# Mixture of experts: the hidden rows turned by VectorE in 32 x 32 squares instead of by TensorE, and nine gather buffers instead of four

## What was changed

Each group of 512 hidden columns is turned by VectorE straight from layer 1's accumulator into `wide[0]`. An instruction transposes four 32 x 32 squares, read from 32 partitions and written to the 32 partitions that the squares belong to; 16 instructions do 512 columns. The relu now sits in ScalarE's copy and in VectorE's subtraction. `h_sb` and the semaphore `m_relu` are gone, and the order of work on TensorE, VectorE and ScalarE is a little different. There are nine gather buffers, and the memory of the feed-forward layer's buffers is laid out anew.

```diff
-GB = 4
+GB = 9
+SQ = 32
+NQ = P // SQ
...
             def expert_step(t, last=False):
                 layer1(t)
-                slot = pe.value_load(tile_slot[0:1, bass.ds(t - 1, 1)], min_val=0, max_val=1)
-                layer2(t - 1, 0, slot, first=isinstance(t, int) and t == 1)
-                turn_h(t, 0)
                 if not last:
                     turn_x(t + 1)
-                layer2(t - 1, 1, slot)
-                turn_h(t, 1)
+                slot = pe.value_load(tile_slot[0:1, bass.ds(t - 1, 1)], min_val=0, max_val=1)
+                layer2(t - 1, slot, first=isinstance(t, int) and t == 1)
...
+            def turn_h(t, j, first=False):
+                dve.wait_ge(m_h, 2 * t + j + 1)
+                if not first:
+                    dve.wait_ge(m_hlo, 2 * t - 1 + j)
+                for i in range(NQ):
+                    for q in range(NQ):
+                        ins = nc.vector.transpose(
+                            wide[0][SQ * q:SQ * (q + 1), j, :].rearrange("p (c n b) -> p c n b", c=4, n=NQ)[:, :, i],
+                            bank[j][SQ * i:SQ * (i + 1), :].rearrange("p (c n b) -> p c n b", c=4, n=NQ)[:, :, q])
+                ins.then_inc(m_hturned, 1)
...
-                nc.vector.tensor_tensor(hT[:, 1, cs, :], wide[0][:, half, :].rearrange("p (c i) -> p c i", c=4),
-                                        hT[:, 0, cs, :].bitcast(F32), ALU.subtract).then_inc(m_hlo, 1)
+                nc.vector.scalar_tensor_tensor(out=hT[:, 1, cs, :], in0=wide[0][:, half, :].rearrange("p (c i) -> p c i", c=4),
+                                               scalar=0.0, in1=hT[:, 0, cs, :].bitcast(F32),
+                                               op0=ALU.max, op1=ALU.subtract).then_inc(m_hlo, 1)
...
             def expert_step(t, first=False, last=False):
-                for j in range(2):
-                    dve.wait_ge(m_h, 2 * t + j + 1)
-                    if not first:
-                        dve.wait_ge(m_hturned, 2 * t - 1 + j)
-                    nc.vector.tensor_scalar(h_sb[:, 512 * j:512 * (j + 1)], bank[j][:], 0.0, None,
-                                            ALU.max).then_inc(m_relu, 1)
-                rest_h(t, 0)
+                turn_h(t, 0, first)
                 if not last:
                     rest_x(t + 1)
+                turn_h(t, 1, first)
+                rest_h(t, 0)
                 rest_h(t, 1)
...
-                nc.scalar.copy(hT[:, 0, 4 * half:4 * half + 4, :],
-                               wide[0][:, half, :].rearrange("p (c i) -> p c i", c=4)).then_inc(m_hhi, 1)
+                nc.scalar.activation(hT[:, 0, 4 * half:4 * half + 4, :],
+                                     wide[0][:, half, :].rearrange("p (c i) -> p c i", c=4), ACT.Relu).then_inc(m_hhi, 1)
...
             def expert_step(m, u, first=False):
                 t = GB * m + u
                 last = t if isinstance(t, int) else 0
-                lead_h(t, 0)
                 if last < MT - 1:
                     lead_x(t + 1)
                 if last < MT - 2:
                     fetch(t + 2, m + (u + 2) // GB, (u + 2) % GB)
                 if not first:
                     store_y(t - 1)
+                lead_h(t, 0)
                 lead_h(t, 1)
```

More of the change, by code:

```diff
@@ L123, in build @@
         early.close()
-        REST = GB * ROW + 4 * GN + GT * D + 2 * D
+        REST = 9 * D + 4 * GN
         rest = sb("rest", [P, REST])
@@ L170, in build @@
         aval = part(TT * MT).bitcast(FP16).rearrange("p (s a) -> p s a", s=2 * TT)
+        at[0] = max(at[0], GB * ROW + D)
         cand_room = part(MT * (E - 1))
@@ L176, in build @@
         xg = later(D)
-        h_sb = later(F)
         y_sb = later(D)
         assert at[0] <= REST, at[0]
[L182 to L186, removed]
+        at[0] = 0
+        ya = [later(D) for _ in range(GT)]
+        yb = [later(D) for _ in range(GT)]
         sg = [later(GN) for _ in range(2)]
         h2 = [later(GN) for _ in range(2)]
-        out_sb = [later(D)] + out_late
-        assert at[0] <= GB * ROW + F + 2 * D, at[0]
+        out_sb = [later(D) for _ in range(GT)]
+        assert at[0] <= REST, at[0]
         tcmp = cand_room[0:1, 0:MT * (E - 1)].rearrange("p (t e) -> p t e", t=MT)
@@ L264, in build @@
         m_h = sem("m_h")
-        m_relu = sem("m_relu")
         m_hturned = sem("m_hturned")
@@ L475, in _ @@
             ps_y, ps_x = bank[2], bank[3]
-            ps_ht = wide[0]
             def split3(dst, lhs, c, w_hi_at, w_lo_at, first, last):
@@ L509, in layer1 @@
                     if not first:
-                        pe.wait_ge(m_relu, 2 * t - 1 + j)
+                        pe.wait_ge(m_hturned, 2 * t - 1 + j)
                     for c in range(DC):
@@ L514, in layer1, with layer2 @@
                     mm.then_inc(m_h, 1)
-            def layer2(t, half, slot, first=False):
-                if half == 0 and not first:
+            def layer2(t, slot, first=False):
+                if not first:
                     pe.wait_ge(m_ycopied, t)
[L519 to L527, removed]
-                if not first:
[L529 to L533, removed]
+                for half in range(2):
+                    pe.wait_ge(m_hlo, 2 * t + half + 1)
+                    for c in range(4 * half, 4 * half + 4):
+                        a = slot * (2 * EW) + (ROOM + D * F // P + c * D)
+                        mm = split3(ps_y[:], hT, c, wslice(a), wslice(a + EW), c == 0, c == HC - 1)
+                mm.then_inc(m_y, 1)
             def expert_step(t, last=False):
                 layer1(t)
-                slot = pe.value_load(tile_slot[0:1, bass.ds(t - 1, 1)], min_val=0, max_val=1)
-                layer2(t - 1, 0, slot, first=isinstance(t, int) and t == 1)
-                turn_h(t, 0)
                 if not last:
                     turn_x(t + 1)
-                layer2(t - 1, 1, slot)
-                turn_h(t, 1)
+                slot = pe.value_load(tile_slot[0:1, bass.ds(t - 1, 1)], min_val=0, max_val=1)
+                layer2(t - 1, slot, first=isinstance(t, int) and t == 1)
             pe.wait_ge(r_tables, 1)
@@ L547, in _ @@
             layer1(0, first=True)
-            turn_h(0, 0, first=True)
             turn_x(1)
-            turn_h(0, 1, first=True)
             expert_step(1)
@@ L555, in _ @@
             slot = pe.value_load(tile_slot[0:1, MT - 1:MT], min_val=0, max_val=1)
-            layer2(MT - 1, 0, slot)
-            layer2(MT - 1, 1, slot)
+            layer2(MT - 1, slot)
             before = E * (EW // CH)
```

## The computation

```python
N, D, E, F = (2304, 512, 8, 1024)
logits = x @ w_gate
noise_scale = np.log1p(np.exp(x @ w_noise))
noisy_logits = logits + noise_scale * noise
top2 = np.argpartition(-noisy_logits, 2, axis=1)[:, :2]
...
for e in range(E):
    for k in range(2):
        mask = top2[:, k] == e
        h = np.maximum(x[mask] @ w1[e], 0.0)
        out[mask] += top2_w[mask, k, None] * (h @ w2[e])
```

## Where the time went without the edit

| | |
|---|---|
| time, median of 3 runs | 1194.18 us (1191.57 to 1205.56) |
| the profiled execution | 1193.81 us, span 1192.2 us |
| busy: TensorE, VectorE, ScalarE, GpSimd | 1124.6, 409.6, 294.0, 483.3 us |
| first gather of GpSimd starts, last ends | 152.57, 250.89 us |
| share of the DMA engines, 200 to 240 us | 0.86, 262 GB/s |
| TensorE's granted clock, 200 to 280, 280 to 320, 320 to 712 us | 1.00, 0.83, 1.00 |

### One profiled run, no edit

The page is one execution under the profiler, slowest core; times in us unless marked ns, Lnnn a source line. Parts: engine busy times, 40 slices in busy tenths (PEclk is TensorE's granted clock), DMA queues, the critical chain, the costliest instruction groups (busy, mean ns, idle before and its releaser), DMA issues.

```text
span 1192.2 us, 19341 instructions
## 1 busy us (share of the span) xinstructions
PE 1124.6 (94%) x6316; PEld 980.6 (82%) x6317; DVE 409.6 (34%) x699; ACT 294.0 (25%) x675; POOL 483.3 (41%) x335
## 2 busy tenths in 40 slices
PE   6999169995999999999999998999999999999998
PEld 5998158884888888888888878999999999999997
DVE  5887532221222222222222224332332423323322
ACT  5888102111112111111121112221121211211211
POOL 6882143368574838392968318610010010100000
PEclk9999579998999999999999999999999999999999
DMA  8998268874242424242434222220020020200000
GB/s 253 305 305 238 80 206 266 279 207 134 78 138 83 130 74 143 82 134 77 141 119 127 89 87 80 89 60 21 1 80 0 8 71 0 79 0 0 27 1 27
DMA packets 61965, 128.74 MB, mean 108 GB/s; under 512 B 12368, under 2 KB 20560, under 8 KB 61936
## 3 DMA queue, kind: packets, MB, share of 16 engines
q0 software_dynamic: 18128, 64.42, 18.7%
q1 hardware_dynamic: 31568, 41.65, 10.5%
q10 hardware_dynamic: 12240, 22.29, 5.6%
HBM read 94.21 MB, written 34.11 MB: 108 GB/s over the span
## 4 chain that ended last, share of the span: by engine, by line
PE 83%; DMA 9%; POOL 4%; DVE 2%; issue 1%; ACT 1%; SPq 0%; POOLq 0%; ACTq 0%; DVEq 0%
PE bank L480 11%; PE bank L482 11%; PE bank L481 11%; PE bank L584 4%; PE bank L586 4%; PE bank L585 4%; PE wide L584 4%; PE wide L586 4%; PE wide L585 4%; DMA rest<-xrows,ids 4%; DMA xsort<-rest 3%; PE wide L602 3%; PE wide L603 3%; PE wide L442 3%; PE wide L604 3%; PE wide L531 2%
## 5 line engine op out<-in xcount | busy, mean ns | idle before, releaser
L1001 POOL TENSOR_TENSOR wts<-stage,cfs 128x1024 fp32r<-128x1024 f32 x82 | 156.0, 1903 | 130.5 <-PE bank L482 119.1
L1003 POOL TENSOR_TENSOR wts<-stage,wts 128x1024 fp32r<-128x1024 f32 x82 | 196.5, 2397 | 6.4
L480 PE MATMUL bank<-wts,xin 128*128 x344 | 142.1, 413 | 14.9 <-POOL wts L1003 12.0
L773 DVE TENSOR_TENSOR hid<-wide,hid 128x512 fp32r<-128x512 f32 x86 | 59.4, 691 | 268.4 <-ACT hid L905 268.4
L480 PE MATMUL bank<-wts,hid 128*128 x344 | 140.3, 408 | 0.3 <-ACT rest L914 0.3
L905 ACT CAST hid<-wide 128x512 fp32r<-128x512 f32 x86 | 50.5, 587 | 365.4 <-PE wide L531 340.8
L481 PE MATMUL bank<-wts,xin 128*128 x344 | 138.2, 402 | 0.0
L482 PE MATMUL bank<-wts,xin 128*128 x344 | 138.2, 402 | 0.0
L482 PE MATMUL bank<-wts,hid 128*128 x344 | 136.6, 397 | 0.0
L481 PE MATMUL bank<-wts,hid 128*128 x344 | 135.8, 395 | 0.0
L1078 POOL DMA_INDIRECT rest<-ysort,posi x36 | 34.3, 954 | 249.8 <-PE bank L567 240.1
(11 more groups left out here) (124 smaller groups left out, 1879.0 us busy)
## 6 DMA issues: line engine op xcount, KB each, us to landing
stage<-wexp POOLq DMA_DIRECT2D x64, 512.0 KB, 4.1
xsort<-rest SPq DMA_DIRECT2D x43, 256.0 KB, 4.1
ysort<-rest ACTq DMA_DIRECT2D x43, 256.0 KB, 2.0
rest<-xsort ACTq DMA_DIRECT2D x42, 256.0 KB, 3.2
stage<-wffn POOLq DMA_DIRECT2D x18, 512.0 KB, 4.0
arena<-vt SPq DMA_DIRECT2D x24, 260.0 KB, 4.8
arena<-kt SPq DMA_DIRECT2D x24, 256.0 KB, 3.6
arena<-qt SPq DMA_DIRECT2D x24, 192.0 KB, 4.6
```

What stands on the lines that cost most here:

```text
L480: pe.matmul(dst, lhs[:, 0, c, :], w_hi_at, start=first, stop=False)
L773: nc.vector.tensor_tensor(hT[:, 1, cs, :], wide[0][:, half, :].rearrange("p (c i) -> p c i", c=4), hT[:, 0, cs, :].bitcast(F32), ALU.subtr ...
L1001: nc.gpsimd.tensor_tensor(hi, stage[u][:], cvec(K_ONE, 1).to_broadcast([P, CH]), ALU.mult).then_inc(w_hi, 1)
L1003: nc.gpsimd.tensor_tensor(lo, stage[u][:], hi.bitcast(F32), ALU.subtract).then_inc(w_lo, 1)
```

## Expected

TensorE was taken to set the pace, with VectorE's turns hidden. Gathers 10 us plus 26 us from 32 later tiles, minus 2 us for longer first and last turns, save 34 us: 1159 us, range 1143 to 1195.

## Timing with the edit

New time over old: 1.0158, so slower.

The changed kernel takes 1215.62 us (median of 4 runs, 1213.32 to 1218.54); the kernel before took 1194.53 us in the same comparison. The ratio is 1.0158 with a 95% interval of 1.0098 to 1.0218: slower by about 21 us, where 35 us less had been forecast.

The account below looks back on a forecast made before the run.

Parts of the forecast that it names:

- VectorE's work hidden behind TensorE's step of 11.7 us: Expert stage: VectorE has 9 to 10.5 us of work a tile against a new period of 11.7 us, closely hidden.
- The estimate of 0.21 us: VectorE's turn: a quarter of 512 columns' time plus some 0.08 us fixed, 0.21 to 0.26 us per instruction.
- The distance of two neighbouring operations in the trace before, 0.61 us: VectorE before the change: start distance of two 512-column instructions from an accumulator, used to estimate one transpose.
- TensorE would gain 0.8 us a tile: Expert stage: taking both turns of hidden rows off TensorE saves roughly 0.8 us a tile, 34 us over 43 tiles.
- I took 10 us: Gathers before the third expert: nine buffers save 10 us, at most a seventh of 98 us.
- The longer first and last tile: Start and end of the expert stage: a longer first and last turn costs about 2 us back.
- The way to the other side: VectorE's turn: 0.35 us per instruction makes 13.6 us a tile, ending near 1235 us; chance of slower 0.17.
- 0.3 us without a source: VectorE's tile in the slower case: about 0.3 us added to 32 x 0.35 + 2.1, giving 13.6 us.

## Review

### Why the prediction was wrong

The kernel became slower because VectorE, not TensorE, now sets the step of the expert stage, the time from one tile to the next. It is 13.18 us where it was 12.55 us, and 41 steps lose 25.5 us. The prediction had VectorE's work hidden behind TensorE's step of 11.7 us. What failed is one term of that work: a transpose of 32 x 128 numbers was put at 0.21 to 0.26 us and took 0.345 us. That makes 32 x 0.345 = 11.0 us of transposes a tile and, with three subtractions of 0.69 us, 13.1 us of VectorE, over the 11.7 us that TensorE needs.

**The estimate of 0.21 us was itself right, for a transpose that follows one like it.** With TensorE idle, eight transposes in a row between fixed partitions started 0.20 us apart. What it left out is that each transpose of this kernel writes another group of 32 partitions than the one before, and every fourth also reads another. Then it starts only when the one before has ended: 0.34 us if the source changes, if the destination changes, or if both do. The distance of two neighbouring operations in the trace before, 0.61 us, came from two that both begin at partition 0, and so it held no warning. Type, broken runs of 32 numbers and traffic of TensorE in the accumulators were tried or read off and cost nothing. The strongest proof is in the kernel: with both halves of a tile turned together, the same 32 instructions ordered so that every second one keeps its partitions took 1156.9 us, and 1244.2 us in the order where none does.

**That TensorE would gain 0.8 us a tile was right.** With half of the transposes left out its step was 11.67 us, and the kernel took 1154.7 us, close to the 1159 us forecast for the whole change. The gain was there, and VectorE did not let it through.

**The gather buffers: a wrong reason, a number near by luck.** I took 10 us, because the DMA engines were 86% busy and so at most a seventh of the 98 us of gathers could go. With nine buffers the gathers took 62 us in place of 98 us; the rate in the gather phase rose from 270 to 389 GB/s. A busy share of 0.86 was no sign of a limit near. In the kernel before, nine buffers alone made 1178.3 us of 1195.8 us. The 12.0 us wait for weights went, and the slow clock behind it, 14.7 us; but the start grew by 5.9 us, because the second tile then came 3.4 us too late through the fuller DMA engines. That leaves some 9 us for the gathers. The rest of the 17.5 us lies mostly behind the experts, 6.3 us in the traces, and has no cause that they show. Beside the slow turn the buffers hardly count: with four buffers in the changed kernel TensorE came late anyway and waited 3.8 us, and the time was 1218.0 against 1215.6 us in another comparison.

**The longer first and last tile were put at 2 us, and are 11.6.** The start, from the first matmul to the first result copied, is 5.3 us longer and the end, from the last result but one to the last, 6.3 us. With the turn on VectorE but four buffers it was 2.6 and 5.4 us. So the end is the turn's: TensorE waits 4.6 us there for the last turn, since it has nothing else left to do, and its next matmuls are 0.43 us apart at the lower clock in place of 0.23. The start is in good part the buffers', by the late second tile just named, and for them the prediction had no cost at all.

**The way to the other side had been named**, a transpose of 0.35 us, but with a reason neither given nor weighed, and with 1235 us. That was too high for two reasons. Its step of 13.6 us held 0.3 us without a source and came 0.4 us over the measured 13.18, some 17 us over 41 steps, and it left out the weight wait that disappears, 14.7 us with the steps about it. The longer start and end take a part of that back.

### What to carry to other kernels

Before moving work to an engine with short instructions, count them by what separates two starts in that very sequence, and not by two other operations: on VectorE a change of the 32-partition group between neighbours made the distance of two 32 x 128 transposes 0.34 us in place of 0.20. Order such instructions so that neighbours share source and destination groups, or merge them; where two buffers need the same moves, do them pair by pair. A busy share of the DMA engines under 1 with few transfers in flight says little about the limit; another buffer tells. But with more of them in flight each took longer, a store 6.7 us in place of 4.1, so look for the transfer that something waits for: here the second tile, 3.4 us late.

### What the runs showed of the hardware

- Call a group of 32 partitions a quadrant. That a VectorE instruction is held until the one before has ended, when quadrants change, applies to copies as well: eight 32 x 128 copies between SBUF tiles took 1.83 us with a changing destination and 1.16 us with a fixed one. It is kept for the accumulators and for SBUF apart.
- What the hold adds hardly depends on the length. Transposes between accumulators started 0.24 us apart in place of 0.10 with 32 columns, 0.47 in place of 0.34 with 256, and 0.74 in place of 0.61 with 512.
- Within the same quadrants, moving from partitions 0 to 31 to partitions 32 to 63 is free (1.71 against 1.70 us for eight), and so are runs of 32 numbers 128 apart (1.70 us).
- The DMA engines' share was 0.85 at 270 GB/s and 1.02 at 389 GB/s in the same stretch, 160 to 200 us. The share grew by a fifth and the rate by 44%.
- With nine gather buffers a store of 256 KB took 6.1 to 6.9 us (medians of eleven traces, 150 to 215 us) from issue to landing, with four 3.9 and 4.1 us. In all eleven traces with nine, TensorE waited 2.1 to 4.4 us for the fetch of the second tile; with four it waited 0 and 0.2 us.
- TensorE's granted clock, 0.83 from 280 to 320 us behind the 12 us wait in the kernel before, was 1.00 there once the wait was gone.
